# Two products of each list's tile one-hot made by GpSimd instead of VectorE

## The edit

GpSimd makes both products of `to_tile`. VectorE signals `s_tens` when `to_tile` is written, GpSimd waits for it, makes the products and signals `s_valued` twice, and TensorE's `inverse` waits for `s_valued`. GpSimd's part stands in its queue where the `tens` item stands in the static order, among `gather` and `put`. In the model the three `fill` items of 0.6 us for VectorE become one.

```diff
--- before.py
+++ after.py
@@ -338,7 +338,7 @@
             emit(name, engine, us, key, at)
             clock["R"] = clock[engine] + hop
             if name == "slots":
-                fill += [("tens", 0.6, (key[0], b), clock["R"]) for b in range(3)]
+                fill += [("tens", 0.6, (key[0],), clock["R"])]
                 fill += [("hots", 1.4, (key[0], b), clock["R"]) for b in range(HOTS)]
             gathers()
         elif what == "mlp":
@@ -593,6 +593,7 @@
         sem("s_dconst_p"), sem("s_above"), sem("s_count"), sem("s_cnt8"), sem("s_same"), sem("s_full"), sem("s_one"),
         sem("s_dig"), sem("s_sel"), sem("s_gts"))
 
+    s_tens, s_valued = sem("s_tens"), sem("s_valued")
     s_expert, s_mask, s_off, s_hots, s_inv, s_row_of = (
         sem("s_expert"), sem("s_mask"), sem("s_off"), sem("s_hots"), sem("s_inv"), sem("s_row_of"))
 
@@ -1030,6 +1031,7 @@
             if k + 1 < PHASES and LIST_AT[k + 1][b]:
 
                 e.wait_ge(s_dig, at(k + 1, LIST_AT[k + 1][b] - 1))
+            e.wait_ge(s_valued, 2 * (k + 1))
             e.wait_ge(s_hots, HOTS * k + hi)
             lo, hi = lo * HOT, min(hi * HOT, NTS)
             for i in range(lo, hi):
@@ -1818,23 +1820,17 @@
             e.tensor_copy(tile_f, slot_t).then_inc(s_dve, own.up())
             e.tensor_copy(part_f, slot_p.unsqueeze(2).to_broadcast([P, NTS, 2])).then_inc(s_dve, own.up())
 
-        def tiles_hot(k, n):
-            e.wait_ge(s_dve, own.n)
-            if n == 0:
-                if k:
-                    e.wait_ge(s_inv, len(LISTED) * k)
-                else:
-
-                    e.wait_ge(s_x2, NI)
-                    for i in range(NI - 2, NI):
-                        e.wait_ge(t_x2[i % 2], 16 * (i // 2 + 1))
-                e.tensor_tensor(out=to_tile, in0=iota_t, in1=tile_f.unsqueeze(1).to_broadcast([P, TE, NTS]),
-                                op=ALU.is_equal).then_inc(s_dve, own.up())
-            elif n == 1:
-                e.tensor_tensor(out=valued[:, 0], in0=to_tile, in1=index_i.unsqueeze(1).to_broadcast([P, TE, NTS]),
-                                op=ALU.mult).then_inc(s_dve, own.up())
+        def tiles_hot(k):
+            e.wait_ge(s_dve, own.n)
+            if k:
+                e.wait_ge(s_inv, len(LISTED) * k)
             else:
-                e.tensor_scalar(valued[:, 1], to_tile, part, None, ALU.mult).then_inc(s_dve, own.up())
+
+                e.wait_ge(s_x2, NI)
+                for i in range(NI - 2, NI):
+                    e.wait_ge(t_x2[i % 2], 16 * (i // 2 + 1))
+            e.tensor_tensor(out=to_tile, in0=iota_t, in1=tile_f.unsqueeze(1).to_broadcast([P, TE, NTS]),
+                            op=ALU.is_equal).then_inc(s_tens, 1)
 
         def slots_hot(k, b):
             e.wait_ge(s_dve, own.n)
@@ -1891,7 +1887,7 @@
             elif name == "slots":
                 slots(*at_)
             elif name == "tens":
-                tiles_hot(*at_)
+                tiles_hot(at_[0])
             elif name == "hots":
                 slots_hot(*at_)
             elif name == "rows":
@@ -2046,6 +2042,13 @@
                     e.indirect_dma_start(x3[g % 3][0:rows, t, :], None, x2_dram,
                                          bass.IndirectOffsetOnAxis(row_of[k % 3][0:rows, a:a + 1], 0),
                                          bounds_check=P * NTS - 1, oob_is_err=False).then_inc(t_x3[g % 3][t], 16)
+            elif name == "tens":
+
+                k = at_[0]
+                e.wait_ge(s_tens, k + 1)
+                e.tensor_tensor(out=valued[:, 0], in0=to_tile, in1=index_i.unsqueeze(1).to_broadcast([P, TE, NTS]),
+                                op=ALU.mult).then_inc(s_valued, 1)
+                e.tensor_scalar(valued[:, 1], to_tile, part, None, ALU.mult).then_inc(s_valued, 1)
             elif name == "put":
                 g, t = at_
                 rows, u = tiles_of(g)[t][1], OUT0[g] + t
```

## The computation

```python
N, D, E, F = (10112, 256, 8, 1024)
cap = N // E
flat = logits.flatten()
order = np.argsort(-flat)
for idx in order:
    tok, e = (int(idx) // E, int(idx) % E)
    if assigned[tok] >= 0 or counts[e] >= cap:
        continue
    assigned[tok] = e
    counts[e] += 1
...
for e in range(E):
    mask = assigned == e
    h = np.maximum(x[mask] @ w1[e], 0.0)
    out[mask] = h @ w2[e]
```

## Baseline

| | before |
|---|---|
| median of 3 runs | 1425.05 us (1423.6 to 1426.86) |
| profiled execution, its own time | 1423.45 us |
| span of the profiled execution | 1421.7 us |
| TensorE matmul busy | 1232.7 us, 87% of the span |
| VectorE busy | 869.4 us, 61% |
| ScalarE busy | 584.7 us, 41% |
| GpSimd busy | 358.3 us, 25% |
| chain that ended last | PE 62%, DVE 19%, ACT 7%, issue 5%, DMA 4%, POOL 2% |

### Its profile

How to read it: one execution, slowest core, us unless ns; L and a number is a source line. 1 busy time by engine, 2 the same in 40 slices (tenths; PEclk the granted TensorE clock), 3 DMA queues, 4 the chain that set the end, 5 groups by cost and what they waited for, 6 DMA issues and landing times.

```text
span 1421.7 us, 29493 instructions
## 1 busy us (share of the span) xinstructions
PE 1232.7 (87%) x10363; PEld 992.3 (70%) x10363; DVE 869.4 (61%) x2589; ACT 584.7 (41%) x1277; POOL 358.3 (25%) x370
## 2 busy tenths in 40 slices
PE   7799756689999999999999625869999999989997
PEld 6677545578888888888888513556767575757776
DVE  3456647146666666666655577868687978774222
ACT  4477665025555555555443201313333333323343
POOL 3304646001111111111111102132233241423331
PEclk9899889779999999999999856979999999999999
DMA  8785755614555555555311011212131212132110
GB/s 292 282 362 178 272 188 171 216 60 140 189 179 179 181 185 197 183 183 171 114 35 43 20 58 39 75 42 93 31 104 41 94 53 82 53 115 85 43 49 22
DMA packets 59978, 181.20 MB, mean 127 GB/s; under 512 B 8672, under 2 KB 23136, under 8 KB 56768
## 3 DMA queue, kind: packets, MB, share of 16 engines
q1 hardware_dynamic: 41600, 136.72, 27.9%
q0 software_dynamic: 11472, 31.24, 6.7%
q10 hardware_dynamic: 6768, 11.36, 2.1%
HBM read 128.38 MB, written 50.91 MB: 126 GB/s over the span
## 4 chain that ended last, share of the span: by engine, by line
PE 62%; DVE 19%; ACT 7%; issue 5%; DMA 4%; POOL 2%; SPq 1%; POOLq 0%; ACTq 0%; DVEq 0%
PE bank L961 15%; PE bank L929 14%; PE bank L1022 12%; PE bank L1004 9%; DVE W L1869 2%; DVE arena L1842 2%; DVE arena L1665 2%; PE bank L1036 2%; PE bank L815 2%; ACT arena L1099 2%; PE bank L802 1%; PE bank L913 1%; PE bank L867 1%; PE bank L1047 1%; ACT W L1080 1%
## 5 line engine op out<-in xcount | busy, mean ns | idle before, releaser
L929 PE MATMUL bank<-arena,W 128*128 128x256 f16 (+1 forms) x2256 | 245.6, 267 | 5.8 <-DVE arena L1579 5.7
L961 PE MATMUL bank<-W,arena 128*128 x2064 | 239.8, 276 | 0.0
L929 PEld LDWEIGHTS bank<-arena,W 128*128 x2256 | 209.8, 99 | 33.9 <-issue 6.8
L1022 PE MATMUL bank<-W 128*128 128x256 f16 (+1 forms) x1920 | 230.2, 277 | 2.5 <-DVE W L1869 2.5
L1004 PE MATMUL bank<-W 128*128 128x512 f16 (+1 forms) x1152 | 222.9, 347 | 1.7 <-DVE W L1869 1.2
L961 PEld LDWEIGHTS bank<-W,arena 128*128 128x128 f16 x2064 | 201.1, 98 | 30.1
L1022 PEld LDWEIGHTS bank<-W 128*128 128x128 f16 (+1 forms) x1920 | 186.2, 102 | 23.5 <-DVE W L1869 2.7
L1623 DVE SCALAR_TENSOR_TENSOR arena<-bank,arena 128x512 f16<-128x512 f32 (+1 forms) x188 | 114.0, 640 | 128.3 <-ACT arena L1203 127.9
L1869 DVE SCALAR_TENSOR_TENSOR W<-bank,W 128x512 f16<-128x512 f32 (+1 forms) x192 | 110.9, 594 | 108.8 <-ACT W L1271 108.2
L1004 PEld LDWEIGHTS bank<-W 128*128 128x128 f16 x1152 | 108.2, 99 | 81.3 <-issue 5.7
L2053 POOL DMA_INDIRECT out<-arena,W x80 | 84.0, 1050 | 309.1 <-ACT arena L1280 285.7
(11 more groups left out here) (290 smaller groups left out, 1543.7 us busy)
## 6 DMA issues: line engine op xcount, KB each, us to landing
arena<-w SPq DMA_DIRECT2D x64, 512.0 KB, 3.8
w_halves<-arena SPq DMA_DIRECT2D x32, 512.0 KB, 3.5
W<-w_halves SPq DMA_DIRECT2D x8, 2048.0 KB, 8.7
W<-w SPq DMA_DIRECT2D x6, 2048.0 KB, 10.7
arena<-rows_by_expert SPq DMA_DIRECT2D x39, 258.0 KB, 4.1
rows_mixed<-arena ACTq DMA_DIRECT2D x39, 258.0 KB, 3.4
arena<-vT SPq DMA_DIRECT2D x9, 1024.0 KB, 10.3
W<-q SPq DMA_DIRECT2D x14, 640.0 KB, 5.2
```

The source lines that it names most:

```text
L929: m = e.matmul(bank[c // 2][:, (c % 2) * 2 * P:(c % 2) * 2 * P + n], expert_w(i, wl * KC * FF + k_ * FF + c * P, P), x16[:, (xl * KC + k_) ...
L961: m = e.matmul(y_bank(i, t)[:, 0:CE], h[:, a:a + P], expert_w(i, W2H + (2 * c + wl) * CE, CE), start=(c == 0 and wl == 0 and hl == 0), sto ...
L1022: m = e.matmul(yb[0:rows, 0:C], h2[:, a:a + rows], wb[:, 2 * HW + (2 * c + wl) * C:2 * HW + (2 * c + wl + 1) * C], start=(c == 0 and hl == ...
```

## A guess before measuring

The prediction took VectorE as the chain at the first list and nearly full TensorE as the bound from the second on. Savings of 1.1 + about 2.5 = 3.5 us gave 1421.5 us, range 1415 to 1430.

## On the chip

New time over old: 1.0178, so slower.

The changed kernel takes 1448.62 us in the median (1447.71 to 1451.93, 4 runs) against 1424.32 us before (1420.21 to 1426.86, 4 runs, on the same chip). The ratio is 1.0178, 95% interval 1.0148 to 1.0207: slower, by about 24 us. The profiled spans differ by 1447.1 - 1421.7 = 25.4 us.

A forecast was written before the change was run, and what follows sets the result against it.

The forecast's parts named there:

- The step that failed: GpSimd's time: GpSimd's two products per list: 1.95 and about 1.0 us scaled from its tensor_tensor and cast, 3 us with handovers.
- The gain of 1.1 us at the first list: First list, where VectorE is the chain: 0.62 + 0.46 = 1.08 us of products leave it.
- What the prediction asked for there: First list: GpSimd has the products before the sixth one-hot ends, 6.24 us later.
- five or more us before the first inverse at most lists: Most lists: five or more us lie between products and first inverse once VectorE interleaves other work, so they have slack.
- The 2.5 us at these lists: Second list on: six or seven lists each return 0.3 to 0.5 us where TensorE waits for VectorE.
- The rival named in one sentence: Products behind a four-DMA gather delay TensorE some 5 us at two or three lists, about 1433 us; slower 0.24.

## Afterwards

### Why the prediction was wrong

Forecast was 1421.5 us, range 1415 to 1430, with 3.5 us saved. Measured was 1448.62 us, 24 us more than before.

**Main cause.** TensorE reaches a list's first inverse product before GpSimd's products are ready and stands idle, with all expert products behind it, because its order is static and was made without GpSimd's time. TensorE's idle time before the inverses rose from 8.9 to 28.3 us between 960 and 1330 us, by 19.4 us: 6.04 us at the seventh list, 8.06 us at the eighth, and four times 1.34 us at the third to the sixth. When the order was made again with 6 us for GpSimd's products and no inverse ahead of them, the same work on the same engines took 1426.18 us (ratio to before 1.0026, interval 1.0006 to 1.0047). The changed order with the products on VectorE took 1424.47 us (1.0014), so it isn't the order alone.

**The step that failed: GpSimd's time.** The prediction scaled it from GpSimd's other operations to 3 us per list, 1.95 us for the first product and 1.0 us for the second; both together took 5.4 us in the mean. The first was right (2.00 us in the mean). The second was sized by a cast, at 609 ns for 512 elements, and took 3.44 us in the mean; even with VectorE idle it took 2.45 us. With the second product back on VectorE, where it takes 0.44 us, the kernel took 1431.53 us: some two thirds of the 24 us went with this one operation.

**The step that was missing: the engines slow each other.** At the first list GpSimd's two products took 2.49 + 4.46 = 6.95 us beside VectorE's one-hots, 1.68 + 2.45 = 4.13 us at the eighth with VectorE idle. In turn the six one-hots of the first list took 8.40 us in place of 6.24 us. Over all lists the one-hots rose from 51.6 to 59.8 us, which ate the 8.3 us that VectorE was to save: its busy time fell by 1.1 us only. The gain of 1.1 us at the first list therefore became a loss. From the offset product (the matrix product with `before_b` ahead of the list) to the row numbers that list took 864.18 - 849.65 = 14.53 us before and 866.47 - 851.02 = 15.45 us after. What the prediction asked for there did hold, as GpSimd was done at 860.48 us, ahead of the sixth one-hot's end at 861.69 us; from that end to the row numbers it was 4.8 us in both kernels, so the loss lies in the slower one-hots.

**The slack was there at most lists, and GpSimd used it up.** The prediction counted on five or more us before the first inverse at most lists. From the end of `to_tile` to the moment when TensorE had nothing left ahead of the first inverse, the changed kernel has 5.4 to 7.2 us at the third to the sixth list, but only 1.1 us at the seventh and 2.2 us at the eighth. At the third to the sixth list GpSimd began 1.3 to 3.1 us after `to_tile`, held by stores ahead in its queue, and took 5.3 us, so the products came 6.6 to 8.4 us after `to_tile`. Of the seven lists from the second on, six were late.

**The 2.5 us at these lists did not come.** The prediction took them from shorter waits of TensorE for VectorE. From 960 us on, those before the inverses were 8.8 us against 8.9 us before, those before the offset products 10.0 against 7.1 us. With the changed order and the products on VectorE they were 11.2 and 10.0 us; the 2.4 us less before the inverses are waits at the last two lists, where TensorE waits for GpSimd instead.

**The rival named in one sentence was right in kind and too small.** It said that a list's products can stand behind a gather of four indirect DMAs. This happened at the eighth list: the products started 6.1 us after `to_tile` was ready. With those products moved ahead of the gather, the wait fell from 8.06 to 3.91 us and the span by 4.2 us, though by their intervals the times of the two kernels cannot be told apart. The other late lists had no gather ahead of them. At the seventh GpSimd started at once. At the third to the sixth it stood behind stores (third list: `to_tile` ready at 989.62 us, products from 990.96 us); without that hold its 5.3 us would have fitted into the 5.4 to 7.2 us of slack, so the queue had a part in those four waits too.

**The rest of the 25.4 us of span** is 6.6 us by which TensorE is busy longer with the same products. The granted clock was lower around some of the waits: from 1120 to 1160 us, where TensorE waited 2.00, 1.34 and 1.76 us, it was 0.87 in the mean, so part of the stretch ran at 1.2 GHz, against 1.00 (2.4 GHz) before. Behind the wait of 1.34 us there (the fifth list) nine products of 512 columns took 3.80 us; the same nine took 2.12 us where the changed order ran with the products on VectorE and that wait was absent. It did not fall after each wait: at the fourth and the sixth list the nine took 2.12 us behind the same wait. The next lines are the table by stage, first two stretches of the changed kernel, then one of the kernel before (columns: stretch, length, busy time of TensorE, its weight loads, VectorE, ScalarE and GpSimd, granted clock, DMA share, GB/s):

```profile
1120.00:1160.00 40.00, 34.90 (x315) 23.65 (x314) 29.60 (x70) 9.90 (x19) 10.68 (x8) 0.87 0.16 64
...
1280.00:1320.00 40.00, 30.18 (x308) 21.65 (x307) 15.52 (x37) 8.08 (x16) 13.85 (x11) 0.90 0.22 80
```

```profile
1120.00:1160.00 40.00, 38.05 (x399) 28.96 (x400) 33.40 (x85) 11.23 (x24) 11.60 (x11) 1.00 0.18 64
```

**What stays open** is how the loss divides between GpSimd's own time and the mutual slowing. An estimate from the lengths above: had the two products taken 4.13 us everywhere, the waits would have been shorter by about 1.2 us at each of the third to the sixth list and by 2.9 us at the seventh, some 7.5 of the 19.4 us. With the products made on both engines and none of GpSimd's read, the kernel took 1436.27 us (1.0106), so the slowing can cost some 12 us by itself where one-hots stand in the routing chain; but there VectorE also kept its own products, which were slowed too (1.85 us in place of 0.44 us at three lists). With the order that counts GpSimd's time the one-hots were slowed most, to 66.0 us, and the kernel was only 0.26% above before. What that order is worth without GpSimd's products was not run either: its waits before the offset products are 3.0 us shorter than in the changed kernel, so not all that it won back need be the wait for GpSimd.

### What to carry to other kernels

When work moves to another engine in a static order, give the model of that order the new engine's time and let it hold back what depends on it: here an order made so brought the kernel from 1448.62 to 1426.18 us, with the same operations on the same engines. Size an operation on GpSimd by the same operation, not by a cast, and with the neighbour that will run beside it; 1.08 us on VectorE became 4.1 to 7.0 us. And compare the busy time of the relieved engine before and after: 8.3 us were taken off VectorE and 8.2 us came back as slower one-hots.

### What the runs showed of the hardware that was not expected

On GpSimd the product with one number per partition (one tensor input, fp16) takes 2.45 us for 128 x 860, longer than the 1.68 us of the product of two tensors, both with VectorE idle. The Trainium skill, GPSIMD Engine Reference, section 4.1 Engine selection, calls one-input operations there roughly line-rate; this trace disagrees for this form, which takes 0.44 us on VectorE.

VectorE's fp16 one-hots with two inputs in SBUF and GpSimd's products slow each other: 3.88 us in place of 1.22 us for one one-hot that lay beside both products at their undisturbed 1.68 and 2.45 us (third list of the kernel that makes the products on both engines), and 8.40 us in place of 6.24 us for six, beside products of 6.95 us in place of 4.13 us. The Trainium skill, SBUF — State Buffer, section Who interferes with whom, says that a VectorE instruction with two SBUF inputs contends with a GpSimd instruction that reads SBUF, which agrees. The same section calls the port pair that the two engines share "an exclusive lock". At the first list both together were done in 8.40 us, less than the 6.24 + 4.13 = 10.37 us of turns by whole instructions, so a lock held for whole instructions does not fit these numbers; the section states such a hold only for VectorE's two-port modes, which it says `tensor_tensor` does not have.

A wait that the profile files under "issue" can be a wait for another engine: the four of 1.34 us ended 0.1 us after GpSimd's product, and with the same order and the products on VectorE no wait of that length stood there.
